# Attention values with the high and the low part of V side by side in one stationary operand

### What is the reference?

```python
# q, k, v: (4, 8, 576, 64) float32
scores = q @ k.T / 8, masked so that a query block of 64 rows sees the key blocks up to its own
attn = exp(scores - max) / (sum + 1e-09)
x = (attn @ v), laid out as 2304 tokens x 512
# first expert layer, 4 experts, w1 (4, 512, 1024), w2 (4, 1024, 512)
p = domain_probs / (domain_probs.sum(-1, keepdims=True) + 1e-09)
x = sum_e p[:, e:e+1] * (relu(x @ w1[e]) @ w2[e])
# second layer
h = x @ w_in;  solu = h * softmax(h);  ln = (solu - mean) / sqrt(var + 1e-06) * g_ln
out = ln @ w_out
```

### What does the change do?

- High and low part of V of one head (64 columns each) stand side by side in one stationary operand of 128 columns. A value product is then two passes, one with the high and one with the low part of the exponentials. Partitions 0 to 63 of the result hold what the high part of V gives, 64 to 127 what the low part gives, and a product low x low comes in that was left out before.
- Every head has value matmuls of its own. The right part is now query blocks 4 to 8 (up to 320 columns, two banks, one for each head), the left part blocks 0 to 3. In one pair that is 28 value matmuls with 6400 columns; before it was 33 matmuls with 9600 columns.
- The two halves of the result are scaled as they are (128 partitions, 1152 columns in three operations; before 128x384 and two of 64x192), stored apart in a DRAM tensor of twice the size, loaded back into two tiles and added by GpSimd (`x_join`, six additions of 128x1536). The reciprocals are spread over 128 partitions x 1152 columns, before 128 x 576.
- The order within a step changes: turns and scores alternate one by one, the value products of the right part all come after the last turn, the left part of the pair before comes after the first scores. VectorE and ScalarE have their rows in a matching order. The turns hold other tiles but are still seven.
- GpSimd makes the high parts of q and v with a copy where it added a zero. Sums and splits of x for the expert layer are ordered anew, and the second group of the first tokens is made one or two steps later.

```diff
-             ((4, 2), (5, 2), (0, 0), (1, 0)),
-             ((2, 0), (3, 0), (2, 1), (3, 1))]
-    T8, T8R, T67, T67B, T45, T0145, T23 = range(len(TURNS))
+             ((4, 2), (5, 2), (2, 1), (3, 1)),
+             ((0, 0), (1, 0), (2, 0), (3, 0))]
+    T8, T8R, T67, T67B, T45, T452, T0123 = range(len(TURNS))
...
-    ROUNDS = [(B11,), (B21, B22), (T1, T2), (T3, T4)]
+    ROUNDS = [(B21, B22), (B11, T3), (T1, T2), (T4,)]
...
-    R_BLOCKS, L_BLOCKS = 3, 6
-    R_WIDE, L_WIDE = R_BLOCKS * P, L_BLOCKS * BLOCK
-    L_AT = {0: 2 * P, 1: 8 * P, 2: 0}
-    L_FIRST = {0: 0, 1: 2, 2: 4}
+    L_BLOCKS = 4
+    R_BLOCKS = BLOCKS - L_BLOCKS
+    L_WIDE, R_WIDE = L_BLOCKS * BLOCK, R_BLOCKS * BLOCK
+    CHUNK = R_BLOCKS * P
...
-        def v_both(w):
-            return w[:, 0:KC * 3 * DH].rearrange("p (j s d) -> p j s d", j=KC, s=3)[:, :, 1:3, :]
-
-        def v_pair(w, j):
-            return w[:, (3 * j + 1) * DH:(3 * j + 3) * DH]
-
-        def v_alone(w, j, h):
-            return w[:, (3 * j + 2 - 2 * h) * DH:(3 * j + 4 - 2 * h) * DH]
+        def v_part(z):
+            return v_hl[:, :].rearrange("p (m z d) -> p m z d", z=2, d=DH)[:, :, z, :]
+
+        def v_of(j, h):
+            at = (2 * j + 1 - h) * 2 * DH
+            return v_hl[:, at:at + 2 * DH]
+
+        def right_part(low, j, h):
+            if j == KC - 1:
+                return heads_of(pt8_l if low else pt8_h, 0, 1)[:, :, h, :]
+            b0 = 2 if j == 3 else 0
+            return heads_of(ptr_l if low else ptr_h, j * CHUNK + b0 * P, R_BLOCKS - b0)[:, :, h, :]
+
+        def left_part(low, j, h):
+            if j == 0:
+                return heads_of(ptl_l if low else ptl_h, 0, L_BLOCKS)[:, :, h, :]
+            return heads_of(ptr_l if low else ptr_h, 3 * CHUNK, 2)[:, :, h, :]
+
+        def two_heads(t):
+            return t[:, :].rearrange("p (h x) -> p h x", h=2)
 
...
                     sp.wait_ge(left_scaled, p)
-                for h in range(2):
-                    sp.dma_start(r_sb[h * DH:(h + 1) * DH, :], r_dram[h, :].partition_broadcast(DH)).then_inc(r_loaded, 16)
+                    sp.wait_ge(right_scaled, 2 * p)
+                sp.dma_start(r_sb[:, :], r_dram.rearrange("h x -> (h x)").partition_broadcast(P)).then_inc(r_loaded, 16)
 
             def store_x(p):
                 sp.wait_ge(right_scaled, 2 * (p + 1))
                 sp.wait_ge(left_scaled, p + 1)
                 b, c = p // DC, p % DC
-                sp.dma_start(x_dram[c * P:(c + 1) * P, b * SEQ:(b + 1) * SEQ], x_n[:, :]).then_inc(x_stored, 16)
+                for z in range(2):
+                    sp.dma_start(x_dram[z * D + c * P:z * D + (c + 1) * P, b * SEQ:(b + 1) * SEQ
+                                        ].rearrange("(h d) x -> d h x", h=2),
+                                 two_heads(x_n)[z * DH:(z + 1) * DH, :, :]).then_inc(x_stored, 16)
 
...
             def load_x(sg, t):
-                sp.wait_ge(x_stored, 16 * min(PAIRS, DC * (sg + 2)))
+                sp.wait_ge(x_stored, 32 * min(PAIRS, DC * (sg + 2)))
                 if sg == 0 and t == 0:
-                    sp.wait_ge(w1_ready, 3 * HALF_F - 1)
+                    sp.wait_ge(w1_ready, 3 * HALF_F)
+                elif sg == 0 or (sg == 1 and t == 0):
+                    sp.wait_ge(x_low, NR * (2 * sg + t - 1) + 2)
                 else:
-                    sp.wait_ge(x_low, NR * (2 * sg + t - 1) + 2)
-                rows = x_source(sg)[0]
-                for h in range(2):
-                    c = 2 * h + t
-                    sp.dma_start(rows[:, h * 2 * GROUP:(h + 1) * 2 * GROUP],
-                                 x_dram[c * P:(c + 1) * P, sg * 2 * GROUP:(sg + 1) * 2 * GROUP]).then_inc(x_loaded, 16)
+                    sp.wait_ge(x_added, 2 * sg + t)
+                for z, rows in enumerate((x_top, x_bottom)):
+                    for h in range(2):
+                        c = z * DC + 2 * h + t
+                        sp.dma_start(rows[:, h * 2 * GROUP:(h + 1) * 2 * GROUP],
+                                     x_dram[c * P:(c + 1) * P, sg * 2 * GROUP:(sg + 1) * 2 * GROUP]).then_inc(x_loaded, 16)
 
...
-                pool.tensor_tensor(q_h[p % 2], q_raw[p % 2], wide, ALU.add).then_inc(q_high, 1)
+                pool.tensor_copy(q_h[p % 2], q_raw[p % 2]).then_inc(q_high, 1)
...
-                nat = v_nat[:, :].rearrange("p (j s d) -> p j s d", j=KC, s=2)
-                pool.tensor_tensor(v_both(v_h), nat, zero[:, 0:1].unsqueeze(2).unsqueeze(3).to_broadcast([P, KC, 2, DH]),
-                                   ALU.add).then_inc(v_high, 1)
+                nat = v_nat[:, :].rearrange("p (m d) -> p m d", d=DH)
+                pool.tensor_copy(v_part(0), nat).then_inc(v_high, 1)
                 pool.wait_ge(v_high, p + 1)
-                pool.tensor_tensor(v_both(v_l), nat, v_both(v_h).bitcast(f32), ALU.subtract).then_inc(v_split, 1)
+                pool.tensor_tensor(v_part(1), nat, v_part(0).bitcast(f32), ALU.subtract).then_inc(v_split, 1)
 
...
+            def x_join(sg, t):
+                i = 2 * sg + t
+                pool.wait_ge(x_loaded, 64 * (i + 1))
+                if i >= 1:
+                    pool.wait_ge(x_low, NR * (i - 1) + 2)
+                    pool.wait_ge(x_sums, 4 * i)
+                pool.tensor_tensor(x_source(sg)[0], x_top, x_bottom, ALU.add).then_inc(x_added, 1)
+
+            def x_add(sg, t, part):
                 i = 2 * sg + t
                 rows, made_t = x_source(sg)
-                b12, b21, b22 = rows[:, GROUP:2 * GROUP], rows[:, 2 * GROUP:3 * GROUP], rows[:, 3 * GROUP:4 * GROUP]
-                t1, t2, t4 = (made_t[:, x * GROUP:(x + 1) * GROUP] for x in (0, 1, 3))
-                quarters = rows.rearrange("p (q x) -> p q x", q=4)
-                both = made_t.rearrange("p (a b x) -> p a b x", a=2, b=2)[:, :, 0, :]
-                pool.wait_ge(x_loaded, 32 * (i + 1))
-                if i >= 1:
-                    pool.wait_ge(x_low, NR * i)
-                pool.tensor_tensor(both, rows.rearrange("p (a b x) -> p a b x", a=2, b=2)[:, :, 1, :], quarters[:, 0:2, :],
-                                   ALU.subtract).then_inc(x_sums, 1)
-                pool.wait_ge(x_sums, 3 * i + 1)
-                pool.tensor_tensor(t2, b22, t1, ALU.subtract).then_inc(x_sums, 1)
-                pool.wait_ge(x_sums, 3 * i + 2)
-                pool.tensor_tensor(t4, b21, t2, ALU.subtract).then_inc(x_sums, 1)
+                b11, b12, b21, b22 = (rows[:, x * GROUP:(x + 1) * GROUP] for x in range(4))
+                t1, t2, t4 = (made_t[:, x * GROUP:(x + 1) * GROUP] for x in range(3))
+                if part == 0:
+                    pool.wait_ge(x_added, i + 1)
+                    if i >= 1:
+                        pool.wait_ge(x_low, NR * i)
+                    pool.tensor_tensor(t1, b12, b11, ALU.subtract).then_inc(x_sums, 1)
+                    pool.wait_ge(x_sums, 4 * i + 1)
+                    pool.tensor_tensor(b12, b22, b12, ALU.subtract).then_inc(x_sums, 1)
+                else:
+                    pool.tensor_tensor(t2, b22, t1, ALU.subtract).then_inc(x_sums, 1)
+                    pool.wait_ge(x_sums, 4 * i + 3)
+                    pool.tensor_tensor(t4, b21, t2, ALU.subtract).then_inc(x_sums, 1)
 
...
             def scale_left(p):
-                dve.wait_ge(r_loaded, 32 * (p + 1))
+                dve.wait_ge(r_loaded, 16 * (p + 1))
                 dve.wait_ge(left_done, p + 1)
-                dve.tensor_tensor(x_n[:, 0:L_WIDE], outp[:, 512:512 + L_WIDE], r_sb[:, 0:L_WIDE], ALU.mult
-                                  ).then_inc(left_scaled, 1)
-
-            def scale_right(p):
-                dve.wait_ge(r_loaded, 32 * (p + 1))
-                dve.wait_ge(right_done, p + 1)
+                dve.tensor_tensor(two_heads(x_n)[:, :, 0:L_WIDE],
+                                  outp[:, 0:2 * L_WIDE].rearrange("p (h x) -> p h x", h=2),
+                                  two_heads(r_sb)[:, :, 0:L_WIDE], ALU.mult).then_inc(left_scaled, 1)
+
+            def scale_right(p, h):
+                dve.wait_ge(r_loaded, 16 * (p + 1))
+                dve.wait_ge(right_done, 2 * p + h + 1)
                 if not (isinstance(p, int) and p == 0):
-                    dve.wait_ge(x_stored, 16 * p)
-                for h in range(2):
-                    rows, crossed = slice(h * DH, (h + 1) * DH), slice((1 - h) * DH, (2 - h) * DH)
-                    dve.tensor_tensor(x_n[rows, L_WIDE:SEQ].rearrange("p (b x) -> p b x", b=R_BLOCKS),
-                                      heads_of(outp, 0, R_BLOCKS)[crossed, :, h, :],
-                                      r_sb[rows, L_WIDE:SEQ].rearrange("p (b x) -> p b x", b=R_BLOCKS),
-                                      ALU.mult).then_inc(right_scaled, 1)
-
-            def step(p, par, first=False, scores=True, ahead=True):
+                    dve.wait_ge(x_stored, 32 * p)
+                cols = slice(h * SEQ + L_WIDE, (h + 1) * SEQ)
```

(184 more changed lines are left out.)

182 lines of the change are left out of this document (78 added, 104 removed).

### What did one profiled run look like?

How to read it: one execution, slowest core, us unless ns; L and a number is a source line. 1 busy time by engine, 2 the same in 40 slices (tenths; PEclk the granted TensorE clock), 3 DMA queues, 4 the chain that set the end, 5 groups by cost and what they waited for, 6 DMA issues and landing times.

```text
span 1193.3 us, 16755 instructions
## 1 busy us (share of the span) xinstructions
PE 1169.8 (98%) x6194; PEld 1042.4 (87%) x6194; DVE 642.3 (54%) x1155; ACT 428.4 (36%) x928; POOL 369.2 (31%) x333
## 2 busy tenths in 40 slices
PE   7999999999999999999999999999999999999997
PEld 6999999888999989989989989889889877888886
DVE  7888887654343534334443434453434478567764
ACT  6777887332323221113311112321112354433422
POOL 5666784252414300004300004400003453423410
PEclk9999999999999999999999999999999999999998
DMA  7777774675572404071505062604034100000000
GB/s 172 174 193 190 183 185 127 266 242 209 186 282 68 170 11 174 1 255 54 203 1 185 1 212 62 212 27 151 35 116 158 54 1 9 27 19 26 27 18 36
DMA packets 98740, 140.97 MB, mean 118 GB/s; under 512 B 40816, under 2 KB 69488, under 8 KB 98544
## 3 DMA queue, kind: packets, MB, share of 16 engines
q1 hardware_dynamic: 98672, 140.06, 37.1%
HBM read 105.16 MB, written 26.03 MB: 110 GB/s over the span
## 4 chain that ended last, share of the span: by engine, by line
PE 90%; DVE 3%; ACT 3%; DMA 2%; POOL 1%; issue 1%; SPq 0%; DVEq 0%; POOLq 0%; ACTq 0%
PE s L1643 35%; PE outp L1511 25%; PE s L1511 14%; PE ring L1511 11%; PE ring L1522 3%; PE ring L1777 1%; ACT ptr_h L852 1%; DVE ptr_l L1140 1%; PE s L1720 1%; ACT pr L847 1%; DMA r_scratch<-rt_sb 0%; DMA qb<-q_hl 0%; DMA r_sb<-r_scratch 0%; DVE probs_n L1292 0%; DVE ln_l L1405 0%
## 5 line engine op out<-in xcount | busy, mean ns | idle before, releaser
L1643 PE MATMUL s<-xr,w1s 128*128 128x384 f32 x2016 | 381.4, 336 | 0.3 <-DVE u L1342 0.3
L1643 PEld LDWEIGHTS s<-xr,w1s 128*128 128x128 f32 x2016 | 354.7, 188 | 15.0 <-DVE u L1342 0.7
L992 ACT ACTIVATE hid_h<-u 128x384 fp32r<-128x384 f32 x96 | 50.5, 526 | 381.9 <-DVE u L1342 260.6
L706 POOL TENSOR_TENSOR sums<-stage 128x256 f32<-128x256 f32 x20 | 14.7, 737 | 390.3 <-DMA stage<-in_moe_w 265.3
L1643 PE MATMUL s<-w1s,yop_h 128*128 128x512 f32 x252 | 86.3, 400 | 3.6 <-DVE h_b L1386 1.9
L1511 PE MATMUL s<-k_h,qb 128*128 128x288 f32 (+8 forms) x320 | 75.4, 325 | 7.6 <-DVE qb L1220 5.7
L847 ACT ACTIVATE pr<-s,neg_max 128x576 f32<-128x576 f32 (+2 forms) x144 | 75.0, 525 | 20.7 <-DVE neg_max L1133 17.3
L988 ACT ACTIVATE hid_h<-s 128x384 fp32r<-128x384 f32 x48 | 23.6, 491 | 153.2 <-PE s L1643 153.2
L1342 DVE TENSOR_TENSOR u<-s,u 128x384 f32<-128x384 f32 x48 | 26.7, 556 | 94.9 <-PE s L1643 94.9
L1511 PE MATMUL ring<-w_h,hid_h 128*128 128x512 f32 x192 | 76.7, 399 | 0.0
L1253 DVE TENSOR_TENSOR u<-s,m 128x384 f32<-128x384 f32 x48 | 26.7, 557 | 92.7 <-PE s L1643 92.7
(11 more groups left out here) (162 smaller groups left out, 2425.3 us busy)
## 6 DMA issues: line engine op xcount, KB each, us to landing
xr<-x_stash SPq DMA_DIRECT2D x77, 768.0 KB, 6.0
stage<-in_moe_w SPq DMA_DIRECT2D x64, 256.0 KB, 5.1
x_stash<-x_tmp SPq DMA_DIRECT2D x12, 768.0 KB, 4.4
qb<-q_hl SPq DMA_DIRECT2D x30, 288.0 KB, 5.3
x_stash<-xr SPq DMA_DIRECT2D x1, 5376.0 KB, 16.8
k_raw<-in_k SPq DMA_DIRECT2D x16, 288.0 KB, 3.3
q_over<-in_q SPq DMA_DIRECT2D x16, 288.0 KB, 3.9
r_sb<-r_scratch SPq DMA_DIRECT2D x32, 144.0 KB, 3.2
```

What stands on the lines that cost most here:

```text
L706: pool.tensor_tensor(s1, a21, a22, ALU.add).then_inc(w1_sums, 1)
L992: act.activation(hid[slot][0][:, :], source[:, :], ACT.Relu).then_inc(hid_high, 1)
L1643: last = pe.matmul(target, x, y, start=start and i == 0, stop=stop and i == 2, skip_group_check=True)
```

### How long did it take before?

| what | before |
|---|---|
| median time of the runs | 1192.31 us |
| the profiled execution: its time / its span | 1195.17 us / 1193.3 us |
| TensorE matmul (PE) busy | 1169.8 us, 98% of the span, 6194 matmuls |
| VectorE (DVE) busy | 642.3 us, 54% |
| ScalarE (ACT) busy | 428.4 us, 36% |
| GpSimd (POOL) busy | 369.2 us, 31% |
| chain that ended last | PE 90%, DVE 3%, ACT 3%, DMA 2%, POOL 1%, issue 1% |
| DMA queue 1 | 140.06 MB in 98672 packets |

### What happened to the run time?

Run time went up by 2.0%.

The changed kernel took 1217.26 us (median of four runs, 1214.56 to 1219.23) where the kernel before took 1192.66 us on the same chip (1190.87 to 1194.09): 1.0204 times the time before, 95% interval 1.0189 to 1.0219. That is 24.6 us slower; 1175 us was forecast.

The account below looks back on a forecast made before the run. TensorE was taken to bound attention: 21 us saved over 16 pairs, less 4 us of new waiting behind VectorE, gives 17 us off. Forecast 1175 us, 8 times in 10 between 1167 and 1185 us; faster by over 0.2% 0.93.

Parts of the forecast that it names:

- TensorE sets the pace, 1.3 us a pair goes, 21 us in all: Attention: TensorE, busy 99.30 of 100 us, loses matmul columns; 1.3 us a pair saved, 21 us over 16 pairs.
- as priced: Attention's value matmuls: twelve at 0.154 us, four at 0.123, twelve narrow at 0.11 to 0.12; about 3.7 us for 5.0.
- The extra transfers are in large pieces and wait behind nothing that TensorE needs at once: Added DMA traffic of the attention result: claimed not to delay TensorE; no time was charged for it.
- the sum: Whole kernel: 21 us saved on TensorE minus 4 us of new waiting, 17 us off.
- Two additions fall into steps where GpSimd has some 4 us free: GpSimd in attention: two 128x1536 additions, about 3.7 us each, fit into steps with some 4 us free.
- The copies were indeed shorter than the additions of zero: GpSimd: its copies were called likely shorter than the additions of zero; no size given.
- VectorE's longer chain gives back 0.2 to 0.3 us a pair: Attention: scaling grows from 1.26 to about 1.65 us, VectorE 93% busy; new waiting 0.2 to 0.3 us a pair, 4 in all.
- lie under the expert products: Behind attention: the other GpSimd additions are hidden under expert products, which need their operands much later; no cost charged.
- The strongest way to the other side: Rival: VectorE's chain or GpSimd's additions before the last step delay TensorE over 1.4 us a pair; about 1196 us; slower 0.05.

### Why was the prediction wrong?

**The outcome and its cause.** 24.6 us slower (1217.26 for 1192.66 us) where 17 us faster was forecast. The main cause is the path of the attention result through DRAM, which the change made heavier: each head's reciprocals are spread to 128 instead of 64 partitions, two halves are stored, and both are loaded back and added, all transfers in one queue. With the spreading and the store back at about their bytes of before (so that x is incomplete), and every wait and the order left as changed, the kernel took 1194.49 us, 0.9997 of the time before: these added bytes are worth the whole loss against the kernel before. With all bytes kept but the reload and the additions during attention left out it took 1198.69 us, 1.0044, so most of the loss hangs on that reload too; two pairs beside it took 17.9 and 22.0 us where the others took 13.0 us. (That run also lacks the smaller reload of the kernel before, which held up no pair there: none but the first took over 13.0 us.) The added bytes and the reload were not taken away together. The gain that was forecast is missing for a second reason, the waits for that path, which the kernel before had too: only with the reload during attention left out and the reciprocals spread once for all pairs was it received, 1172.33 us, 0.9814.

**TensorE sets the pace, 1.3 us a pair goes, 21 us in all: right in size, wrong as to what it reaches.** The matmuls came out as priced (3.7 us a pair): eight left and twenty right matmuls took 3.5 us (kernel of 1172.33 us) to 3.8 us (changed kernel, at the full clock) where 5.0 us stood. In the kernel of 1172.33 us TensorE was busy 30.00 of 30 us and a pair took 11.1 us for 12.8 us before; that is 22 us less in the whole time. So the matmul saving is real, but in the changed kernel it was not received.

**"The extra transfers are in large pieces and wait behind nothing that TensorE needs at once": this is the step that failed.** It was an assertion without a row, and the sum priced the transfers at nothing. Large pieces still take engine time: 0.88 busy for 0.75 before, from 30 to 180 us. Where 576 KB a pair were put into the kernel of 1172.33 us in place of the spreading, with nobody waiting for them, the DMA engines were busy 0.96 of the time at 12.0 us a pair. That is, as an estimate, 11.6 us of their time in a pair, more than the 11.1 us that TensorE needs; the time rose from 0.9814 to 0.9953. And the transfers were waited for: in the changed kernel VectorE's scaling stood 33.4 us for the store of x, and TensorE 22.0 us for that scaling (30 to 220 us).

**The slack of the loop was not looked at.** In every pair the reciprocals go to DRAM and come back, and the store of x, which frees the only tile for the next scaling, is issued behind that. The kernel before has this loop too. Its queue shows it (the store of the reciprocals, their spreading, the store of x):

```profile
158.27 0.30 SPq L502 DMA_DIRECT2D r_scratch<-rt_sb  x1
...
160.13 1.18 SPq L510 DMA_DIRECT2D r_sb<-r_scratch  x2
161.41 0.53 SPq L516 DMA_DIRECT2D x_rows<-x_n  x1
```

From the turn with the reciprocals (a transpose on TensorE) to the free tile it took some 7.5 us (157.25 to 161.41, and 3.3 us of landing), and the scaling that needed the tile came at 167.79 us, about 3 us later: hidden behind TensorE. The change shortens TensorE's part and lengthens the trip: the reciprocals' store took 3.56 us in one round of the loop in the changed kernel (132.79 to 143.12 us), at most 1.86 us in these rows of before (158.27 to 160.13 us), the store of x lands in 4.6 us for 3.2 us (medians from 30 to 180 us), and the left values now stand between the scaling and the next turn. With 8 of 1152 columns in the spreading and no reload, but all waits and the doubled store of x, pairs still took 12.5 us and the time was 1.0011 of before: of 1.7 us that TensorE could gain in a pair, 0.3 us came through. With the store as well as the spreading at about the bytes of before, all but the longest pair took 12.1 us, and 0.7 us came through.

**Waits or bytes?** Both, each enough to take the gain away. Moving the store of x ahead of the wait for the reciprocals gave 1220.16 us (1.0228) and only handed VectorE's wait over to them. Without the reload the kernel takes 1198.69 us (1.0044). From there, letting VectorE wait for neither transfer, with all bytes kept, gave about 3 us (1.0022), not clear of the noise. Taking the trip of the reciprocals away, with the store of x early, gave 27 us (0.9814); the bytes of the spreading bring 17 us of it back and the waits 23 us.

**Two additions fall into steps where GpSimd has some 4 us free: right duration, wrong start.** An addition took 3.46 us (3.7 forecast). But GpSimd works in order and stood 11.3 us before one of them, waiting for its load. ScalarE's cast of x waited for the addition with a turn behind it, which held TensorE for 4.8 us, and the split of V came late, for which the queue waits; that pair took 22.0 us. With reload and addition left out the time fell to 1.0044, by 19 us. The copies were indeed shorter than the additions of zero: 0.72 us for 1.25 us on 128x640.

**VectorE's longer chain gives back 0.2 to 0.3 us a pair: not where the time went.** The scaling took 1.66 us (1.65 forecast), and VectorE at 93% busy did not hold TensorE up in the kernel of 1172.33 us.

**Additions behind attention "lie under the expert products": wrong by 8 us.** After the last inversion of the sums, which ends the rhythm of pairs, the changed kernel took 993.3 us, before 985.3 us. TensorE waited 5.75 us once, while the chain ran through the late reload, its 3.52 us addition and ScalarE's casts in order. Moving a store of 5376 KB out of the way changed nothing (1.0201). With the spreading and the store of x at about their bytes of before the stretch took 988.7 us, so the added bytes have a part in it; the exact chain stays open.

**The strongest way to the other side was named too small.** It was that about 1196 us come out if VectorE's chain or the additions on GpSimd make TensorE wait over 1.4 us a pair; 1.4 us of waiting for 1.3 us saved makes some 1194 us, so that even this rival nearly broke even. GpSimd's part was right; that transfers set the length of every pair was missing.

What stays open: how much of the 22.0 us pair is the load's bytes and how much its place in two in-order queues, since they were removed together; the 8 us behind attention; and what is left when both the added bytes and the reload are gone while the waits stay.

### What carries over to other kernels?

Before a saving on the busiest engine is booked, walk once around each loop that leaves the core for DRAM and returns within the same step, write its length beside the step's, and compare that with the step's new length: the slack here was about 3 us of 12.8, and the saving with the longer trip used it up. Price added transfers as engine time for a step (share times step length) as one prices matmul columns; at 0.75 busy there was no room for both twice the result traffic and a shorter step. An addition that waits for a load should not stand in an in-order engine ahead of work that the critical engine needs.

### What did the runs show of the hardware?

A store of 4.5 KB took from at most 1.9 us (before) to 7.74 us (after), with what was queued ahead of it: the longest came behind four loads of 384 KB, two of 288 KB and two placements of 288 KB of q, all issued within the 8.4 us ahead of it. The Trainium skill, page DMA: Bandwidth & Descriptors, section Queues, rings and completion order, states that each DMA engine consumes the descriptors of a queue in ring order; this trace is in keeping with it, since the small store was issued last at 148.92 us and landed at 156.66 us; single descriptors are not in it.

Two big transfers issued close together each take their part of the engines: with the store of x (two of 288 KB) moved ahead of it, the spreading of 576 KB landed after 6.2 us instead of 4.3 us, and the store after 3.9 us instead of 4.6 us.

After idle stretches of up to 5 us TensorE's granted clock fell from 1.00 to 0.94 on average over 30 to 180 us, that is to the lower of its two levels (1.2 instead of 2.4 GHz) for a part of the time: the pitch of a matmul of the left part was 0.22 us at 163.50 us and 0.11 us at 133.73 us. Waiting thus costs more than its own length, and the cost is not on any line of waits. The Trainium skill, page TensorE: Matmul & The Clock Gate, section HAM oscillation — how this bites in real kernels, names waits on DMA between bursts of matmuls as a cause of such a fall; the traces here agree, since the clock stayed at 1.00 in the kernel without the trip (100 to 130 us) and in the kernel before.
